# First sorted tile gathered partly ahead, second-layer weights split inside each tile

**Profile.** How to read it: one execution, slowest core, us unless ns; L and a number is a source line. 1 busy time by engine, 2 the same in 40 slices (tenths; PEclk the granted TensorE clock), 3 DMA queues, 4 the chain that set the end, 5 groups by cost and what they waited for, 6 DMA issues and landing times.

```text
span 1644.0 us, 21622 instructions
## 1 busy us (share of the span) xinstructions
PE 1591.8 (97%) x7651; PEld 1326.7 (81%) x7652; DVE 622.2 (38%) x1125; ACT 469.7 (29%) x861; POOL 356.2 (22%) x556
## 2 busy tenths in 40 slices
PE   7999999999999999999999999999999998889997
PEld 6999998778888888888888888888888876667886
DVE  5888887343221211211222322221122354754323
ACT  4777777112111110101211211111110233644213
POOL 4455444100300300110030030030021000753323
PEclk8999999999999999999999999999999997899999
DMA  6555553100200110110110020020012023574210
GB/s 150 141 119 122 131 137 124 51 1 0 76 28 1 55 47 0 51 51 0 51 51 0 10 92 0 0 85 17 0 51 77 1 81 125 180 281 144 87 45 24
DMA packets 45303, 110.42 MB, mean 67 GB/s; under 512 B 5894, under 2 KB 7942, under 8 KB 45264
## 3 DMA queue, kind: packets, MB, share of 16 engines
q1 hardware_dynamic: 40960, 100.00, 19.7%
q0 software_dynamic: 3504, 8.14, 1.5%
q10 hardware_dynamic: 800, 1.77, 0.5%
HBM read 81.57 MB, written 7.87 MB: 54 GB/s over the span
## 4 chain that ended last, share of the span: by engine, by line
PE 86%; DVE 5%; issue 3%; POOL 3%; DMA 1%; ACT 1%; POOLq 0%; DVEq 0%; ACTq 0%
PE psum L432 24%; PE psum L434 24%; PE psum L433 24%; PE psum L696 3%; PE psum L685 2%; PE psum L709 1%; PE psum L710 1%; PE psum L686 1%; DMA p_now<-weights,idx_now 1%; PE psum L667 1%; DVE row_min L1262 1%; PE psum L721 1%; PE psum L973 1%; DVE pt_lo L1252 1%; PE psum L813 1%
## 5 line engine op out<-in xcount | busy, mean ns | idle before, releaser
L1124 ACT ACTIVATE h_hi<-psum 128x512 fp32r<-128x512 f32 x192 | 114.7, 598 | 891.8 <-PE psum L434 891.8
L432 PE MATMUL psum<-xt_lo,w_hi 128*128 128x512 f32 x768 | 305.6, 398 | 0.2 <-DVE xt_lo L1355 0.2
L434 PE MATMUL psum<-xt_hi,w_lo 128*128 128x512 f32 x768 | 304.5, 396 | 0.0
L433 PE MATMUL psum<-xt_hi,w_hi 128*128 128x512 f32 x768 | 304.4, 396 | 0.0
L432 PE MATMUL psum<-w_lo,h_hi 128*128 128x512 f32 x768 | 303.6, 395 | 0.0
L433 PE MATMUL psum<-w_hi,h_hi 128*128 128x512 f32 x768 | 300.5, 391 | 0.0
L434 PE MATMUL psum<-w_hi,h_lo 128*128 128x512 f32 x768 | 300.4, 391 | 0.0
L1498 DVE SCALAR_TENSOR_TENSOR h_lo<-psum,h_hi 128x512 fp32r<-128x512 f32 x192 | 132.7, 691 | 368.9 <-ACT h_hi L1124 368.8
L465 POOL CAST w_hi<-w_raw 128x512 fp32r<-128x512 f32 x64 | 40.0, 626 | 823.2 <-PE psum L434 813.9
L1552 DVE SCALAR_TENSOR_TENSOR tok<-psum,route,tok 128x512 f32<-128x512 f32 x84 | 57.5, 744 | 350.3 <-PE psum L434 350.3
L432 PEld LDWEIGHTS psum<-xt_lo,w_hi 128*128 128x128 f32 x768 | 144.6, 188 | 35.1 <-DVE xt_lo L1355 0.4
(11 more groups left out here) (272 smaller groups left out, 1975.4 us busy)
## 6 DMA issues: line engine op xcount, KB each, us to landing
w_raw<-in_moe_w_dram SPq DMA_DIRECT2D x27, 2048.0 KB, 8.2
k_hh<-k_hi SPq DMA_DIRECT2D x32, 192.0 KB, 3.0
w_raw_odd<-in_moe_w_dram SPq DMA_DIRECT2D x3, 2048.0 KB
w_odd_raw<-in_moe_w_dram SPq DMA_DIRECT2D x2, 2048.0 KB, 7.6
k_raw<-in_k_dram SPq DMA_DIRECT2D x8, 384.0 KB, 3.1
v_raw<-in_v_dram SPq DMA_DIRECT2D x16, 192.0 KB, 3.4
k_b<-k_lo SPq DMA_DIRECT2D x16, 192.0 KB, 3.4
x_rows<-tok SPq DMA_DIRECT2D x12, 256.0 KB, 2.1
```

The lines of the kernel that those rows point to most:

```text
L432: pe.matmul(acc, a[0], b[1], start=start, stop=False)
L433: pe.matmul(acc, a[0], b[0], start=False, stop=False)
L434: return pe.matmul(acc, a[1], b[0], start=False, stop=stop)
L1124: act.activation(h_s[0][:, f, :], psum[:, f % 4, :], ACT.Relu).then_inc(m1.h_hi, 1)
```

**Old kernel.**

| what | value |
|---|---|
| median of three runs | 1644.67 us (1644.44 to 1647.29) |
| profiled execution, its own time | 1645.81 us |
| span of its trace | 1644.0 us |
| TensorE busy | 1591.8 us (97%) |
| VectorE busy | 622.2 us (38%) |
| ScalarE busy | 469.7 us (29%) |
| GpSimd busy | 356.2 us (22%) |
| mean granted TensorE clock | 0.985 of full |

**Task.**

```python
N, D, E, F = (1536, 512, 8, 1024)
def _moe_ref(x, w_gate, w1, w2):
    ...
    for e in range(E):
        h = np.maximum(x @ w1[e], 0.0)
        ye = h @ w2[e]
        out += P[:, e:e + 1] * ye
def _moe2_ref(x, expert_emb, tau, w1, w2):
    xn = x / (np.linalg.norm(x, axis=-1, keepdims=True) + 1e-06)
    en = expert_emb / (np.linalg.norm(expert_emb, axis=-1, keepdims=True) + 1e-06)
    logits = xn @ en.T / tau
    expert_idx = np.argmax(logits, axis=1)
    ...
    gate_w = probs[np.arange(N), expert_idx]
    for e in range(E):
        mask = expert_idx == e
        h = np.maximum(x[mask] @ w1[e], 0.0)
        out[mask] = gate_w[mask, None] * (h @ w2[e])
```

**Modification.** The rows of the first sorted tile that come from the first ten blocks are gathered during the last part of the first mixture; the gathered rows are turned by a product with a masked identity, and the rows of the last two blocks are added to the same sums by products with one-hot matrices. The first mixture's last blocks are finished before the first-layer splits instead of after them. In the second mixture the w2 split leaves GpSimd: ScalarE and VectorE split the next expert's w2 inside every tile, again in each tile of the same expert. The first-layer split stays at the end of an expert, from a buffer of its own. Buffers are laid out anew for this.

```diff
+    w1_p = [[[[w[:, kd, c * 512:(c + 1) * 512] for c in range(2)] for kd in range(KD)] for w in w1_s],
+            [[[x[:, kd, 1024:1536] for x in xt] for kd in range(KD)],
+             [[w1_odd_lo[:, kd, c * 512:(c + 1) * 512] for c in range(2)] for kd in range(KD)]]]
+    w2_p = [[[x[:, f // 2, f % 2 * 512:f % 2 * 512 + 512] for f in range(KF)] for x in xt],
+            [[w[:, f, :] for f in range(KF)] for w in w2_s]]
...
-    w2_raw_of = [place("w2_raw_odd", [P, KF, DM], F32, small), w2_raw]
+    w2_raw_of = [w2_raw, place("w2_raw_odd", [P, KF, DM], F32, small)]
...
+    HOT = TT - 2
+    FIRST_PART, LAST_PART = (0, CT, CT + 2, HOT), (CT - 1, CT + 1, HOT - 1, TT - 1)
...
-        def store_x(t):
+        def store_x(t, done):
             sp.wait_ge(m1.y, (E - 1) * TT + t + 2)
-            sp.dma_start(x_rows_v[t // IT, :, t % IT, :], tok[:, t, :]).then_inc(s_x_stored, 16)
+            sp.dma_start(x_rows_v[t // IT, :, t % IT, :], tok[:, t, :]).then_inc(done, 16)
 
         for t in range(2 * CT):
-            store_x(t)
-        sp.wait_ge(m1.up, CH * KF * E + 1)
+            store_x(t, s_x_stored)
+            if t < TT - HOT:
+                sp.dma_start(x_rows_v[(HOT + t) // IT, :, (HOT + t) % IT, :], tok[:, t, :]).then_inc(s_x_filled, 16)
+        sp.wait_ge(s_x_filled, 32)
+        sp.wait_ge(m2.w2_lo, KF)
         sp.wait_ge(m2.w1_in, 16)
-        sp.dma_start(w1_odd_raw[:], m2.wa[1]).then_inc(m2.w1_in, 16)
-        for t in range(2 * CT, TT - 1):
-            store_x(t)
-        sp.wait_ge(m2.w1_lo, 1)
+        sp.dma_start(w1_raw_b[:], m2.wa[1]).then_inc(m2.w1_in, 16)
+        for t in range(2 * CT, HOT):
+            store_x(t, s_x_stored)
+        for t in range(HOT, TT):
+            store_x(t, s_x_last)
+        sp.wait_ge(m1.down, CH * E + 1)
+        sp.wait_ge(m2.w2_in, 16)
+        sp.dma_start(w2_raw_of[1][:], m2.wb[1]).then_inc(m2.w2_in, 16)
+        sp.wait_ge(s_x_stored, 16 * HOT)
+        sp.wait_ge(s_x_last, 32)
+        sp.wait_ge(s_squares, TT)
+        sp.wait_ge(s_xrow_t, 1)
         sp.wait_ge(m2.w1_in, 32)
-        sp.dma_start(w1_raw[:], m2.wa[2]).then_inc(m2.w1_in, 16)
-        store_x(TT - 1)
-        sp.wait_ge(s_x_stored, 16 * TT)
-        sp.wait_ge(s_squares, 2 * CT)
-        sp.wait_ge(m2.w2_in, 16)
-        sp.dma_start(w2_odd_raw[:], m2.wb[1]).then_inc(m2.w2_in, 16)
+        sp.dma_start(w1_raw2[:], m2.wa[2]).then_inc(m2.w1_in, 16)
+        sp.wait_ge(s_p_ready, 1)
+        sp.dma_start(weights_v, per_tok[:, 2, :].rearrange("p (b t) -> p b t", b=B)).then_inc(s_p_stored, 16)
+        sp.wait_ge(s_first_lo, 1)
+        sp.wait_ge(m2.w1_lo, 2)
         sp.wait_ge(m2.w2_in, 32)
         sp.dma_start(w2_raw_of[0][:], m2.wb[2]).then_inc(m2.w2_in, 16)
-        sp.wait_ge(s_p_ready, 1)
-        sp.dma_start(weights_v, per_tok[:, 2, :].rearrange("p (b t) -> p b t", b=B)).then_inc(s_p_stored, 16)
+        sp.wait_ge(s_start, 1)
         for e in range(3, E):
-            done = 1 if e == 3 else e - 1
-            sp.wait_ge(m2.w2_lo, KF * done)
-            sp.wait_ge(s_w2_dve, 4 * done)
+            split_until = sp.value_load(start_i[0:1, e - 2:e - 1], min_val=1, max_val=SLOTS - 1)
             sp.wait_ge(m2.w2_in, 16 * e)
+            sp.wait_ge(m2.w2_lo, KF * (split_until + 1))
+            sp.sem_inc(s_load_go, 1)
             sp.dma_start(w2_raw_of[e % 2][:], m2.wb[e]).then_inc(m2.w2_in, 16)
             sp.wait_ge(m2.w1_lo, e)
             sp.wait_ge(m2.w1_in, 16 * e)
-            sp.dma_start(w1_raw[:], m2.wa[e]).then_inc(m2.w1_in, 16)
+            sp.dma_start(w1_raw2[:], m2.wa[e]).then_inc(m2.w1_in, 16)
...
+        pool.wait_ge(s_x_stored, 16 * HOT)
         pool.wait_ge(s_first_idx, 1)
         gather(x_row[:], x_rows, first_idx[:], s_xrow)
         pool.wait_ge(m2.routed, 1)
+        pool.wait_ge(s_x_last, 32)
         pool.wait_ge(s_xrow_t, 1)
         gather(x_row[:], x_rows, tab[:, 1, 1:2], s_xrow)
-        pool.wait_ge(s_p_ready, 1)
-        w2_lo2(0, 0, w2_raw, [(6, 4), (7, 4)])
+        pool.wait_ge(m2.w1_lo, 1)
         first_w1_lo(range(2, KD))
         pool.wait_ge(s_p_stored, 16)
-        upper = [(f, 2) for f in range(4, KF)]
-        store_tiles(0)
-        w2_lo2(1, 1, w2_odd_raw, [(f, 1) for f in range(2, KF - 1)] + [(KF - 1, 3)])
-        w2_lo2(2, 0, w2_raw_of[0], upper)
-        store_tiles(1)
-        w2_lo2(3, 1, w2_raw_of[1], upper)
-        with pool.Fori(1, E // 2 - 1) as e2:
-            for u in range(2):
-                store_tiles(2 * e2 + u)
-                w2_lo2(2 * e2 + u + 2, u, w2_raw_of[u], upper)
-        for u in range(2):
-            store_tiles(E - 2 + u)
+        with pool.Fori(0, E) as e:
+            store_tiles(e)
...
+        def last_rows(t):
+
+            pe.wait_ge(s_hot, t - HOT + 1)
+            for kd in range(KD):
+                mm = pe.matmul(psum[:, 2 + kd, 0:P], tok[:, t, kd * P:(kd + 1) * P], hot[:, t - HOT, :],
+                               start=t == HOT, stop=t == TT - 1)
+            if t == TT - 1:
+                mm.then_inc(s_xrow_t, 1)
...
+            if t == HOT and f == 3:
+                pe.wait_ge(s_added, 3)
+                pe.matmul(psum[:, 5, 0:1], table[0:CELLS, :], ident[0:CELLS, 0:1], start=True, stop=True).then_inc(s_first, 1)
...
-        table_part(TT - 2, 3)
         turn_token(TT - 1, 0)
-        keep_busy(4)
+        keep_busy(6)
         token_logits(TT - 1, 1)
-        keep_busy(8)
-        token_rank(TT - 1, 2)
+        last_rows(HOT)
+        token_rank(TT - 1, 6)
         pe.wait_ge(s_total_in, 1)
-        pe.matmul(psum[0:E, 5, 0:1], counts[:, TT % 2, :], ones_b[:, 0:1], start=True, stop=True).then_inc(s_total, 1)
-        keep_busy(10)
-        table_part(TT - 1, 3)
-        pe.wait_ge(s_added, 3)
-        pe.matmul(psum[:, 4, 0:1], table[0:CELLS, :], ident[0:CELLS, 0:1], start=True, stop=True).then_inc(s_first, 1)
+        pe.matmul(psum[0:E, 1, 32:33], counts[:, TT % 2, :], ones_b[:, 0:1], start=True, stop=True).then_inc(s_total, 1)
+        pe.wait_ge(s_squares, TT)
+        table_part(HOT, 0)
+        pe.wait_ge(s_diag, 1)
+        pe.wait_ge(s_xrow, 16)
+        for kd in range(KD):
+            pe.matmul(psum[:, 2 + kd, 0:P], x_row[:, kd * P:(kd + 1) * P], diag[:], start=False, stop=False)
+        last_rows(TT - 1)
         pe.wait_ge(s_begin_in, 1)
         pe.matmul(psum[0:CELLS, 6, 32:33], earlier[0:E, :], spot[0:E, 5:6], start=True, stop=True)
         pe.matmul(psum[0:1, 6, 48:48 + E + 1], spot[0:E, 4:5], reach[0:E, :], start=True, stop=True).then_inc(s_begin, 1)
+        table_part(TT - 1, 0)
+        pe.wait_ge(s_added, 4)
         pe.wait_ge(s_slot_in, 1)
         pe.matmul(psum[:, 7, 0:COLS], table[0:CELLS, :], slot_of[0:CELLS, :], start=True, stop=True).then_inc(s_slots, 1)
-        pe.wait_ge(m2.routed, 1)
-        keep_busy(12)
+        pe.wait_ge(s_start, 1)
         pe.wait_ge(s_first_lo, 1)
...
+                pe.wait_ge(m2.w2_lo, KF * (i + 1) if more else KF * (first + 1))
                 pe.wait_ge(s_y2, i + 1)
...
+                        w2_hi2(0, 0, w2_raw, (2 * t, 2 * t + 1))
...
+        def first_x_hi():
+            act.wait_ge(s_xrow_t, 1)
+            act.copy(x_s[0][:], psum[:, 2:2 + KD, 0:P]).then_inc(s_x_hi, 1)
...
+        def expert2(e, u, w1=True, w2=True):
             first, end = tile_range(act, e)
             with act.Fori(first, end) as i:
                 y_tile(i)
+                if w2:
+                    act.wait_ge(m2.w2_lo, KF * (i + 1))
+                    w2_hi2(e + 1, 1 - u, w2_raw_of[1 - u], range(0, KF - 1))
                 for c in range(2):
                     act.wait_ge(s_g_t, 2 * i + c + 1)
                     act.copy(g_s[0][:, 4 * c:4 * c + 4, :].rearrange("p f i -> p (f i)"),
                              psum[:, 6 + c, :]).then_inc(s_g_hi, 1)
                     if c == 0:
+                        if w2:
+                            w2_hi2(e + 1, 1 - u, w2_raw_of[1 - u], (KF - 1,))
                         x_hi(i + 1)
-            if more:
-                w1_hi2(e + 2, u, w1_raw)
-                act.wait_ge(s_down2, end + 1)
-                w2_hi2(e + 2, u, w2_raw_of[u])
-
-        act.wait_ge(s_x_stored, 16 * TT)
-        w2_hi2(1, 1, w2_odd_raw, range(0, 4))
-        x_hi(0)
+            if w1 and u == 0:
+                w1_hi2(e + 2, w1_raw2)
+            if w1 and u == 1:
+                w1_hi2_odd(e + 2, w1_raw2)
...
+            if t >= HOT:
+                link(dve.scalar_tensor_tensor(hot[:, t - HOT, :], lane_up[:], spot[:, 1:2],
+                                              chosen[:, 0:1].to_broadcast([P, P]), ALU.is_equal, ALU.mult))
+                dve.sem_inc(s_hot, 1)
+            if t == TT - 1:
+                dve.wait_ge(s_total, 1)
+                link(dve.tensor_scalar(spot[0:E, 6:7], psum[0:E, 1, 32:33], P / 2 - 0.5, EVEN, ALU.add, ALU.add))
+                link(dve.tensor_scalar(spot[0:E, 4:5], spot[0:E, 6:7], EVEN, float(P), ALU.subtract, ALU.max))
```

(182 more changed lines are left out.)

77 lines of the change are left out of this document (33 added, 44 removed).

**Forecast.** TensorE was taken to set the pace almost everywhere, except in the passage between the mixtures and the first sorted tiles. The terms -5 - 4 - 2 + 4 = -7 us were rounded to 1637 us, range 1625 to 1648 us.

**Effect.** The edit saved 1.1% of the run time.

The changed kernel took 1626.76 us (median of four runs, 1625.66 to 1626.99) against 1644.56 us for the kernel before: a ratio of 0.9888, 95% interval 0.9871 to 0.9905, or some 18 us (1.1%) less. That is faster, as forecast, and near the lower edge of the forecast range (1625 to 1648 us), but the move is 18 us where some 7 us were forecast.

What follows compares the result with a forecast made beforehand.

Steps and rivals of the forecast that it cites:

- the passage to the first sorted tile: Between the two mixtures: no full table or gather behind the last block, VectorE's bookkeeping still ahead; 5 us less, not 10.
- the waits for block sums: First mixture's last blocks: most of TensorE's 6.7 us wait for sums queued behind first-layer splits goes; 4 us less.
- the first five tiles: Second mixture, early: freeing GpSimd removes its w2 wait, but weights still arrive at the same rate; 2 us gain.
- The later tiles and expert changes: Second mixture: eight more VectorE subtractions per tile plus the first-layer split at expert changes delay its relu; 4 us loss.
- The way to the other side: ScalarE and VectorE waits for unlanded w2, some 4 us at five short experts, give about 1655 us; slower by over 0.2%: 0.13.

**Why the prediction was right in direction and wrong in size.**

The main cause of the outcome is the order of VectorE's work in the last four blocks of the first mixture. Each block's sum stood behind one or two first-layer splits of 1.1 to 1.2 us, and TensorE, which turns the block next, waited for it. With the sum first, and nothing else changed in the kernel before, the time fell by 8.4 us (0.9949, interval 0.9933 to 0.9965); with only that order put back in the changed kernel it rose by 9 us, to 1635.71 us. The second cause is that GpSimd no longer makes w2 low parts between its stores and gathers: the kernel before without these took 5.6 us less (0.9966, interval 0.9953 to 0.9979). Added up they are 14 of the 18 us. No run isolates the remaining 4 us, or the early gather of the first tile; by the traces the stretches outside these two moved by no more than 1 us each.

The forecast was a sum of four terms: -5 us in the passage to the first sorted tile, -4 us for the waits for block sums, -2 us in the first five tiles and +4 us in the later ones (from 1644.67 us they make 1637.7, a little more than the 1637 written down). In the two traces these four places moved by +0.9, -11.6, -6.9 and -1.0 us. All four sizes were wrong. That the time still came out just inside the forecast range is in part luck: had the 5 us of the passage been kept as well, it would lie below 1625 us.

- **The wait for block sums, forecast at -4 us: the place was right, the size wrong, and this step failed by most.** It took the waits for the whole cost of the old order. They did shrink by 4.6 us, from 6.7 to 2.1, but up to the turn of the last block the trace gained 11.6 us, and the order alone was worth 8.4 us in time. What was left out is what follows a wait: behind the two waits of 2.06 us the granted clock fell (0.61 and 0.66 in the 5 us windows there), and products started 0.43 us apart instead of 0.23. With only the order changed, the waits for sums and for the table's products fell by 6.2 us together (8.7 to 2.5, as in the changed kernel) and the stretch by 11.3 us; the lower clock's windows make up the other 5.1 us, an estimate. The mean clock of whole executions rose with it from 0.985 to 0.988. One limit: filler products in the waits kept the clock at 1.00 in one traced execution, where the stretch was 4.5 us shorter though the sums came no sooner (3.2 us against another trace of the old code), but over ten executions they gave neither a shorter time (ratio 1.0002) nor a higher mean clock (0.986 in both kernels).
- **The passage to the first sorted tile, forecast at -5 us: that gain came and was given back.** The first product of the second mixture starts 12.3 us after the last turn instead of 17.2, 4.9 us sooner. But tile 0's first turn then waits 4.50 us for its relu, and more products before it run at the lower clock, so that the stretch from the last turn to this one is some 1 us longer than before. This step failed because the prediction looked only for VectorE's bookkeeping ahead of the x split and not at GpSimd beside it. GpSimd now starts four subtractions while VectorE is in that bookkeeping, and one VectorE operation that takes 0.17 us otherwise ended after 5.51 us, with GpSimd's fourth. With GpSimd held until the gate weights were done, the operation took 0.17 us and the stretch fell from 23.8 to 19.9 us. The Trainium skill, page "SBUF — State Buffer", section "Who interferes with whom", says that the two engines share a pair of ports under an exclusive lock which a `tensor_scalar` between SBUF operands can need, and that the other then blocks fully. The held operation is one of these and the trace agrees, 5.51 against 0.17 us; the two `tensor_tensor` operations ahead of it took 0.17 us each.
- **The first five tiles, forecast at -2 us: too small.** They went from 77.9 to 70.8 us by TensorE's timeline. The prediction saw that GpSimd's w2 splits cost time there but held that the arrival of the weights would keep most of it. The kernel before, rid of these splits, took 71.8 us for the same tiles, against 74.9 to 80.4 us in three traces with the splits: the splits, and the gathers that GpSimd starts behind them, were the larger limit. On the old chain of waits no weight load stands in these tiles. The limit by arrival is real but smaller: it shows once, as a ScalarE wait of 4.6 us for expert 3's first-layer weights, whose load took 11.20 us.
- **The later tiles and expert changes, forecast at +4 us: wrong in sign.** From tile 5 to tile 14 a tile took 12.48 us (112.36 us for nine) against 12.56 before. VectorE has eight more subtractions in a tile, but they lie where it used to wait: ahead of a relu it waited 66.5 us in all for TensorE before and 10.6 us after, and 38.5 us are now waits for ScalarE's w2 copies. TensorE's waits for a relu went from six (6.3 us in all) to two (9.2 us in all), both in the first tiles and none at a later expert change.
- **The way to the other side, in-order waits for w2 that hasn't landed at each of five short experts, some 4 us each:** one such wait came, for first-layer weights, and not five.

**What to carry to other kernels.**

When an engine makes sums that another engine waits for and also work that is due much later, look at the order of its queue at each sum: here moving splits of one microsecond each behind the sum was worth 8 us. Price a wait on TensorE with what follows it, by the granted clock of the next stretch, and not by the wait alone. When work is moved to start earlier, look at what the other engine of a shared port does at that moment, since a gain ahead of a tile can be handed back inside it. And before a difference between two traces is believed, look how far traces of the same code differ: here by 1.3 us in the last blocks (42.4 and 41.1) and by 3 us in the first five tiles (77.9 and 74.9).

**What the runs showed of the hardware.**

A VectorE operation that takes 0.17 us was held for 5.5 us, through the tail of a gather's issue and four GpSimd subtractions of 1.28 us one after another: it wasn't let in between them. With the same GpSimd work moved next to VectorE's w2 subtractions, none was held that long, but both slowed: two VectorE subtractions took 2.79 us instead of 1.29, and GpSimd's last two 1.74 and 1.73 us instead of 1.28.
